# Attention heads in pairs on the two halves of the TensorE array, one pair per two slots of the expert

### Which function is being tuned?

```python
scores = scale * np.matmul(q, k.transpose(0, 1, 3, 2))
scores = np.where(masks[None], scores, -1e9)
attn = np.exp(scores - np.max(scores, axis=-1, keepdims=True))
attn = attn / (np.sum(attn, axis=-1, keepdims=True) + 1e-09)
x = matmul(attn, v)                                   # -> 1152 tokens x 512
p = domain_probs / (domain_probs.sum(-1, keepdims=True) + 1e-09)
for e in range(4):                                    # 512 -> 1024 -> 512
    out += p[:, e:e + 1] * (np.maximum(x @ w1[e], 0.0) @ w2[e])
h = out @ w_in                                        # 512 -> 2048
g = (a0 + a1*h + a2*h**2 + a3*h**3) / (1 + |b0|*|h| + |b1|*h**2 + 1e-6)
return g @ w_out
```

### What was edited?

Scores and value products are issued for both heads of a pair, tile by tile in turn, the first head on one half of the array and the second on the other. The attention part of the loop runs once per two slots of the expert: transposes of both heads, one outer product, both value products, both scores (of the pair after the next), and then the inner and outer product of the second slot. The scores of pairs 0 to 5 run before the expert. The score and the transposed blocks use `ps_a` and `ps_q` in the loop; before it, other banks too. The value products alternate between `ps_b` and a bank of `ps_o`; the orders on ACT, DVE and POOL follow.

```diff
+        def score_bank(u):
+            w, half = divmod(u, 2)
+            if w < FIRST_PAIRS and w % 2:
+                return ps_o[:, half, :]
+            return (ps_a, ps_q)[half]
+        def turned_bank(u):
+            w, half = divmod(u, 2)
+            return ps_h[:, half, :] if w < FIRST_PAIRS else (ps_a, ps_q)[half]
+        def value_bank(w):
+            return ps_o[:, 2, :] if w % 2 else ps_b
...
+            def scores(w):
+                ...
                 for t in range(TILES[kind]):
+                    for half in (0, 1):
+                        buf = qk[kind][half * HD:(half + 1) * HD, pair % 2, :]
+                        last = nc.tensor.matmul(score_bank(2 * w + half)[0:TQ[kind], t * TK[kind]:(t + 1) * TK[kind]],
+                                                buf[:, t * TQ[kind]:(t + 1) * TQ[kind]],
+                                                buf[:, GN + t * step:GN + t * step + TK[kind]],
+                                                start=True, stop=True)
...
+            def values(w):
+                ...
                 for t in range(TILES[kind]):
+                    for half in (0, 1):
+                        last = nc.tensor.matmul(
+                            value_bank(w)[half * HD:(half + 1) * HD, t * TQ[kind]:(t + 1) * TQ[kind]],
+                            vv[kind][0:TK[kind], pair % 2, half, t, :],
+                            pt[0:TK[kind], half, t * TQ[kind]:(t + 1) * TQ[kind]], start=True, stop=True)
...
             for k in range(UNITS - 1):
-                for f in range(FC):
+                for f in range(0, FC, 2):
+                    w = (k + 1) * PAIRS + f // 2
                     inner_product(k, f)
-                    u = (k + 1) * HEADS + f
-                    pe.wait_ge(masked, min(max(u + 2, PURE) if u > HEADS else u + 1, UNITS * HEADS))
-                    turn(u, ps_a)
-                    outer_of_slot(k, f)
-                    values(u)
-                    if u + 2 < UNITS * HEADS:
-                        scores(u + 2, ps_a)
+                    pe.wait_ge(masked, min(2 * w + 4, UNITS * HEADS))
+                    turn(w)
+                    if k or f >= LAG:
+                        outer_of_slot(k, f)
+                    else:
+                        inner_product(k, f + 1)
+                    values(w)
+                    if w + 2 < UNITS * PAIRS:
+                        scores(w + 2)
+                    if k or f >= LAG:
+                        inner_product(k, f + 1)
+                    outer_of_slot(k, f + 1)
...
@@ scalar
+            for w in range(PAIRS):
+                exponentials(2 * w + 2)
+                exponentials(2 * w + 3)
+                if w:
+                    attention_hi(w - 1)
+                take_turned(2 * w)
+                take_turned(2 * w + 1)
+            attention_hi(PAIRS - 1)
             for k in range(UNITS - 1):
-                for f in range(FC):
+                for f in range(0, FC, 2):
...
                     high(k, f)
-                    if u % 2:
-                        attention_hi(u)
+                    take_turned(2 * w)
+                    take_turned(2 * w + 1)
+                    if not (k or f >= LAG):
+                        high(k, f + 1)
+                    if w + 1 < UNITS * PAIRS:
+                        exponentials(2 * w + 2)
+                        exponentials(2 * w + 3)
+                    attention_hi(w)
+                    if k or f >= LAG:
+                        high(k, f + 1)
```

More of the change, by code:

```diff
@@ L33 @@
 LAG = 3
-PURE = HEADS + 2
-W1_STEP = 3
+FIRST_PAIRS = PAIRS
 MASK_AT = (0, PLAIN, HEADS, HEADS + PLAIN)
@@ L298, in _ @@
         def _(pe):
-            def scores(u, bank):
-                g, head = divmod(u, HEADS)
-                kind, pair = kind_of(head), head // 2
+            def scores(w):
+                g, pair = divmod(w, PAIRS)
+                kind = kind_of(2 * pair)
                 pe.wait_ge(qk_in[pair], 16 * (g + 1))
-                buf = qk[kind][head % 2 * HD:(head % 2 + 1) * HD, pair % 2, :]
                 step = TK[1] if kind else TQ[0]
                 for t in range(TILES[kind]):
[L306 to L309, removed]
@@ L311, in turn @@
-            def turn(u, bank):
-                kind = kind_of(u % HEADS)
-                pe.wait_ge(normed, u + 1)
-                for t in range(TILES[kind]):
[L315 to L333, removed]
@@ new lines, in scores @@
+                    for half in (0, 1):
[4 more added lines that the diff above has]
+                                                start=True, stop=True)
+                        if t == TILES[kind] - 1:
+                            last.then_inc(scored, 1)
@@ new lines, in turn @@
+            def turn(w):
+                kind = kind_of(2 * w % HEADS)
+                for u in (2 * w, 2 * w + 1):
+                    pe.wait_ge(normed, u + 1)
+                    for t in range(TILES[kind]):
+                        last = nc.tensor.transpose(turned_bank(u)[0:TK[kind], t * TQ[kind]:(t + 1) * TQ[kind]],
+                                                   soft[0:TQ[kind], u % SOFT, t * TK[kind]:(t + 1) * TK[kind]],
+                                                   ident[0:TQ[kind], 0:TQ[kind]])
+                    last.then_inc(turned, 1)
@@ new lines, in values @@
+            def values(w):
+                g, pair = divmod(w, PAIRS)
+                kind = kind_of(2 * pair)
+                pe.wait_ge(pt_ready, 2 * w + 2)
+                pe.wait_ge(v_in[pair], 16 * (g + 1))
+                if w >= 2:
+                    pe.wait_ge(xa_lo, w - 1)
+                for t in range(TILES[kind]):
+                    for half in (0, 1):
[3 more added lines that the diff above has]
+                            pt[0:TK[kind], half, t * TQ[kind]:(t + 1) * TQ[kind]], start=True, stop=True)
+                        if t == TILES[kind] - 1:
+                            last.then_inc(valued, 1)
@@ L393, in turn_x2 @@
                 last.then_inc(x2_turned, 1)
[L395 to L408, removed]
+            scores(0)
+            scores(1)
+            pe.wait_ge(masked, 2)
+            scores(2)
+            pe.wait_ge(ident_made, 1)
+            turn(0)
+            values(0)
+            pe.wait_ge(masked, 4)
+            scores(3)
+            turn(1)
+            values(1)
+            pe.wait_ge(masked, 6)
+            scores(4)
+            turn(2)
+            values(2)
+            turn(3)
+            pe.wait_ge(masked, 10)
+            scores(5)
+            values(3)
             for k in range(UNITS - 1):
-                for f in range(FC):
+                for f in range(0, FC, 2):
+                    w = (k + 1) * PAIRS + f // 2
                     inner_product(k, f)
-                    u = (k + 1) * HEADS + f
-                    pe.wait_ge(masked, min(max(u + 2, PURE) if u > HEADS else u + 1, UNITS * HEADS))
-                    turn(u, ps_a)
-                    outer_of_slot(k, f)
-                    values(u)
-                    if u + 2 < UNITS * HEADS:
-                        scores(u + 2, ps_a)
+                    pe.wait_ge(masked, min(2 * w + 4, UNITS * HEADS))
[10 more added lines that the diff above has]
+                    outer_of_slot(k, f + 1)
             for k in range(UNITS - 1, len(ITER)):
@@ L440, in exponentials, with take_turned @@
                 last.then_inc(exped, 1)
-            def take_turned(u, bank):
+            def take_turned(u):
                 act.wait_ge(turned, u + 1)
@@ L446, in take_turned, with attention_hi @@
                 n = TK[kind_of(u % HEADS)]
[L447 to L452, removed]
+                nc.scalar.activation(pt[0:n, u % 2, :], turned_bank(u)[0:n, 0:GN], ACT.Copy).then_inc(pt_ready, 1)
+            def attention_hi(w):
+                g, pair = divmod(w, PAIRS)
+                act.wait_ge(valued, 2 * w + 2)
+                nc.scalar.activation(in_token_order(x_hi, pair, g), in_attention_order(value_bank(w), pair), ACT.Copy)\
                     .then_inc(xa_hi, 1)
@@ L479, in _ @@
             nc.scalar.preload_act_table_set("natural_log_exp_and_others")
[L480 to L487, removed]
-            for k in range(UNITS - 1):
-                for f in range(FC):
[L490 to L493, removed]
-                    high(k, f)
-                    if u % 2:
-                        attention_hi(u)
+            exponentials(0)
+            exponentials(1)
+            for w in range(PAIRS):
[6 more added lines that the diff above has]
+            attention_hi(PAIRS - 1)
+            for k in range(UNITS - 1):
+                for f in range(0, FC, 2):
+                    w = (k + 1) * PAIRS + f // 2
+                    high(k, f)
+                    take_turned(2 * w)
[8 more added lines that the diff above has]
+                        high(k, f + 1)
             act.wait_ge(ab_in, 32)
@@ L573, in _, with mask @@
         def _(dve):
```

(78 more changed lines are left out.)

### What does the profiler show before the change?

How to read it: one execution, slowest core, us unless ns; L and a number is a source line. 1 busy time by engine, 2 the same in 40 slices (tenths; PEclk the granted TensorE clock), 3 DMA queues, 4 the chain that set the end, 5 groups by cost and what they waited for, 6 DMA issues and landing times.

```text
span 710.0 us, 9794 instructions
## 1 busy us (share of the span) xinstructions
PE 689.9 (97%) x3716; PEld 612.1 (86%) x3716; DVE 319.2 (45%) x614; ACT 291.4 (41%) x740; POOL 218.5 (31%) x218
## 2 busy tenths in 40 slices
PE   7989899999999999999999999999999999999996
PEld 6778788889999999899999999999898999998984
DVE  6554444522121221212121212223888888888885
ACT  5545254442221112221122221224678776876763
POOL 6644211103222012330023220034452377642212
PEclk9999799999999999999999999999999999999999
DMA  9435211000032000131000240000230000001011
GB/s 309 174 136 163 92 50 46 1 1 1 4 138 97 1 0 1 60 119 59 1 1 0 90 149 0 1 1 35 84 120 1 0 1 1 0 1 46 1 44 45
DMA packets 13078, 36.83 MB, mean 52 GB/s; under 512 B 1832, under 2 KB 2856, under 8 KB 13032
## 3 DMA queue, kind: packets, MB, share of 16 engines
q1 hardware_dynamic: 13032, 36.20, 15.0%
HBM read 33.84 MB, written 2.36 MB: 51 GB/s over the span
## 4 chain that ended last, share of the span: by engine, by line
PE 92%; DVE 3%; ACT 3%; issue 1%; DMA 0%; POOL 0%; POOLq 0%; ACTq 0%
PE ps_h L351 42%; PE ps_o L368 40%; PE ps_a L306 3%; PE ps_b L329 3%; PE ps_a L315 1%; ACT scratch L437 1%; PE ps_o L306 1%; PE ps_o L315 1%; DVE acc L647 0%; DMA scratch<-in_qk_plain 0%; PE ps_a L391 0%; ACT scratch L521 0%; DVE scratch L720 0%; DVE scratch L710 0%; ACT h_hi L546 0%
## 5 line engine op out<-in xcount | busy, mean ns | idle before, releaser
L351 PE MATMUL ps_h<-x_hi,w_hi 128*128 128x384 f32 (+1 forms) x608 | 204.3, 336 | 1.8 <-DVE x_lo L612 1.8
L351 PE MATMUL ps_h<-x_hi,w_lo 128*128 128x384 f32 (+1 forms) x608 | 200.9, 330 | 0.0
L351 PE MATMUL ps_h<-x_lo,w_hi 128*128 128x384 f32 (+1 forms) x608 | 200.2, 329 | 0.0
L632 DVE SCALAR_TENSOR_TENSOR h_lo<-ps_h,h_hi 128x384 fp32r<-128x384 f32 (+1 forms) x104 | 54.8, 527 | 314.3 <-ACT h_hi L460 314.3
L368 PE MATMUL ps_o<-w_hi,h_hi 128*128 128x512 f32 x432 | 171.1, 396 | 7.6 <-POOL h_lo L795 3.2
L368 PE MATMUL ps_o<-w_hi,h_lo 128*128 128x512 f32 x432 | 171.4, 397 | 0.0
L368 PE MATMUL ps_o<-w_lo,h_hi 128*128 128x512 f32 x432 | 170.8, 395 | 0.0
L460 ACT ACTIVATE h_hi<-ps_h 128x384 fp32r<-128x384 f32 (+1 forms) x104 | 48.0, 462 | 253.5 <-PE ps_h L351 253.5
L784 POOL TENSOR_TENSOR w_lo<-raw,w_hi 128x512 fp32r<-128x512 f32 x48 | 61.8, 1289 | 211.6 <-ACT w_hi L465 207.9
L351 PEld LDWEIGHTS ps_h<-x_hi,w_hi 128*128 128x128 f32 x608 | 115.5, 190 | 10.7 <-DVE x_lo L612 2.0
L351 PEld LDWEIGHTS ps_h<-x_lo,w_hi 128*128 128x128 f32 x608 | 115.6, 190 | 5.2
(11 more groups left out here) (70 smaller groups left out, 634.3 us busy)
## 6 DMA issues: line engine op xcount, KB each, us to landing
raw<-in_weights SPq DMA_DIRECT2D x48, 512.0 KB, 3.5
scratch<-in_qk_dil SPq DMA_DIRECT2D x8, 352.0 KB, 3.7
scratch<-in_qk_plain SPq DMA_DIRECT2D x8, 304.0 KB, 3.9
out_t<-acc SPq DMA_DIRECT2D x9, 256.0 KB, 2.1
scratch<-in_v_dil SPq DMA_DIRECT2D x8, 208.0 KB
scratch<-in_v_plain SPq DMA_DIRECT2D x8, 192.0 KB, 3.3
prob<-in_probs SPq DMA_DIRECT2D x1, 18.0 KB, 12.5
a_sb<-in_a SPq DMA_DIRECT2D x1, 2.0 KB, 11.4
```

The source lines that it names most:

```text
L351: last = nc.tensor.matmul(h_of(k, f), w[:, f, dc, :], x, start=dc == 0 and i == 0, stop=dc == DC - 1 and i == 2)
L632: nc.vector.scalar_tensor_tensor(out=h_lo[:, s % RING, 0:n], in0=h_of(k, f), scalar=0.0, in1=h_hi[:, s % RING, 0:n].bitcast(F32), op0=ALU. ...
```

### How long did it take before?

| what | value |
|---|---|
| time, median of 3 runs | 716.79 us (715.17 to 716.95) |
| profiled execution: its own time | 711.82 us |
| profiled execution: span | 710.0 us, granted clock 0.992 |
| PE busy over the span | 689.9 us (97%) |
| ACT, DVE, POOL busy over the span | 291.4, 319.2, 218.5 us |
| first inner product of an expert begins | 33.45 us |
| from 90 to 130 us: PE, ACT, DVE, POOL busy of 40 us | 40.00, 19.19, 17.63, 6.80 us |
| PE's waits from 50 us to 215 us | 0 us of the 8.8 us up to 215 us |
| an `exponentials` call of a plain head (96 x 128 tiles) | 3 x (389 + 189) ns |
| copy of a transposed block out of PSUM, ACT, mean | 411 ns |
| division of a dilated block by its sums, POOL, mean | 877 ns |
| PE, inner product of 12 matmuls at 97.18 us, transpose at 98.72 us, next outer product at 98.94 us | 1.54 us, 0.22 us, 1.56 us to the value product at 100.50 us |

### What was predicted before the run?

PE was taken to bound the kernel, unless a pair's softmax became the longer loop. 9 + 6 + 3 - 2.5 - 1.5 + 1 = 15 us off took 716.8 to 702 us, range 696 to 708.

### What happened to the run time?

Faster: a run takes 3.4% less time than it did.

| | before | after |
|---|---|---|
| median | 715.98 us (4 executions, 707.12 to 716.95) | 689.68 us (4 executions, 689.23 to 690.32) |
| profiled execution: own time | 711.82 us | 689.23 us |
| its span | 710.0 us | 687.4 us |
| first inner product of the expert begins | 33.45 us | 31.33 us |
| PE busy over the span | 689.9 us | 658.7 us |

The ratio after to before is 0.966, 95% interval 0.9582 to 0.9738. The medians differ by 26.3 us, the two profiled executions by only 22.6 us. The first three, on which the prediction was based, all belonged to the long group, and its profiled execution (711.82 us) stands between the two. The changed kernel ran ten times, between 688.4 and 690.3 us.

The account below looks back on a forecast made before the run.

Parts of the forecast that it names:

- The starting time: Whole kernel: the 15 us off were subtracted from 716.8 us, giving 702 us.
- alternation halves the time of scores and values: Loop and its scores moved ahead: pairs at about 0.95 us save 9 us on scores, at 0.8 us 6 us on values.
- The limit of issue: Value products in the loop: their matmuls are shorter and issue may limit them, so a pair takes perhaps 0.8 us.
- The switches between kinds of matmul: PE in the loop: half of the switches go, saving about 3 us.
- The longer chain of the softmax: Loop: about 7.6 us fits PE's 8.1 us for two slots, except first two pairs: about 4 us waits, 1.5 before.
- The prologue: Before the expert: turns ACT-bound (ten exponentials, 19 us, plus copies) and gains only about 1 us.

Follow-up runs that it names:

- a variant that is the same program up to there: Kernel before with the expert probabilities normalised later, behind the second unit's first slot's attention: seven of twelve executions 705.8 to 706.2 us, five 713.8 to 714.5.
- two variants that shorten or remove PE's wait of 1.84 us at the ninth inner product: Kernel before without the two additions of 1e-9: 705.43 us; kernel before with probabilities normalised later: seven executions 705.8 to 706.2 us, five 713.8 to 714.5.

### Why was the prediction wrong?

The main cause of the gain: PE (TensorE) is the bound, and the scores and the value products of two heads now run on the two halves of its array at the same time. A pair of heads costs PE 0.83 to 0.87 us for scores and 0.65 us for values, which is what one head cost before (0.82 to 0.86 and 0.64 us). With both heads put on one half and all else kept, the kernel took 702.2 us; with the halves in use it takes 689.7 us. So the overlap is worth 12.5 us of the measured 26.3 us. Another 8.9 us are, for the most part, a stretch at the lower clock that three of the four compared executions of the kernel before had and the changed kernel has not, and 4.9 us are what grouping two slots gives.

The forecast was 702 us with 696 to 708 us around it; the measured 689.7 us lies outside. Point by point:

- **The starting time was wrong, and this is the step that failed.** The forecast subtracted 15 us from 716.8 us, the median of three executions of the kernel before, and put at nothing what the change does to PE's clock at the start of the expert. The kernel before has two groups of times, 706.7 to 709.1 us (34 of 53 executions) and 715 to 717.2 us (19), and those three were all of the long one, which is bad luck. In a traced long execution (of a variant that is the same program up to there) PE's clock stays at its lower level until about 58 us instead of 36 us; the value products of the fourth slot then begin 8.2 us later. It happens where PE pauses three times for 0.5 us in the first slots of the expert, waiting for a copy on ACT (ScalarE): with these pauses filled by unused matmuls the kernel before took 706.7 to 709.6 us in all of twelve executions, none long. The changed kernel has the long group no more (ten executions from 688.4 to 690.3 us). Its first slots put the inner product of the next chunk where those pauses were, and its trace shows no such wait in the loop; that this is why the long group is gone is likely but was not tested by itself. Against a short execution of before (707.1 us) the change gives 17.4 us. The forecast of 15 us off was near that; taken from the right time it would have said 692 us, and a range as wide would have held the result. There were signs for this: the profiled execution of before took 711.8 us, 5 us less than the median, and had a low stretch of its own from 74.6 to 84.3 us, behind a wait of 1.84 us that the table before leaves out.
- **That alternation halves the time of scores and values was right.** It was read from the prologue of the kernel before, where two heads on different halves happened to overlap. The sizes were too careful: scores of a pair at 0.95 us are 0.87 us or less, values at 0.8 us are 0.65 us. Over the loop the scores gave 18.5 - 10 x 0.85 = 10.0 us (forecast 9) and the values 15.4 - 12 x 0.65 = 7.6 us (forecast 6). The limit of issue that the forecast allowed for the values did not show.
- **The switches between kinds of matmul** were put at 3 us in all. A pair of slots (two chunks of the expert, with one pair of heads) went from 9.64 to 7.86 us, of which scores and values are 1.50 us; the other 0.28 us, twelve times, are 3.4 us.
- **The longer chain of the softmax** was forecast to fit into two slots except in the first pairs, and to cost 4 us. In the trace PE waits for nothing in the loop from 71 us on. Between the first and the twenty-fifth inner product of the expert the gain is 115.3 - 99.8 = 15.6 us (against the 707.1 us execution), so 10.0 + 7.6 + 3.4 - 15.6 = 5.4 us were given back. PE's waits in the loop grew from 3.8 to 6.1 us, and a stretch at the lower clock behind the longest of them, 3.5 us, costs about 2.3 us. The place was right, the cause only in part: beside the latency, an addition of three columns on DVE (VectorE) that takes 0.15 us elsewhere is held for 2.0 us while POOL (GpSimd) works. With all such additions left out the kernel took 685.5 us, 4.2 us less, of which 2.3 us are the lower clock that no longer follows.
- **The prologue** gained 2.2 us, where 1 us was forecast.

With these sizes the forecast's sum is 10.0 + 7.6 + 3.4 + 2.2 - 5.4 = 17.8 us instead of 15 us (the 5.4 us being what is left over, it must come out near the 17.4 us measured). That is 2.8 us; the other 8.5 us of the distance to 26.3 us are the starting time.

Issuing in turn matters less than the pairing itself. With the matmuls issued head by head the kernel took 693.9 us, 4.2 us more; of one head's scores PE then overlaps only the last three matmuls with the next head's. Of the 17.4 us against a short execution, 12.5 us are the overlap (4.2 us of them due to the strict turn), and 4.9 us are what grouping gives net: with no overlap the stretch from the first to the twenty-eighth inner product is still 8.4 us shorter than before, of which 0.6 us per pair of slots is seen in its steady part, and the expert starts 3.1 us later.

What stays open: within the short and within the long executions of the kernel before there are two groups again, 2 us apart (707 and 709 us, 715.4 and 717 us). The granted clock tells them apart: in the 49 executions for which it is on record it is 0.999 or 1.000 in every one of the faster of each two and 0.997 or 0.998 in every one of the slower. In two variants that shorten or remove PE's wait of 1.84 us at the ninth inner product, it is 0.999 or 1.000 in all of 22 executions. So the 2 us look like a shorter low stretch behind that wait, but no trace was taken of such an execution. No trace was taken of a 717 us execution of the unchanged kernel either; the low stretch until 58 us was seen in a 714 us execution of a variant that is the same up to that point. Why one execution keeps the lower clock through the same pauses and another doesn't is not shown.

### What carries over to other kernels?

If matmuls use half of the array's rows or columns and PE is the bound, issue two independent ones in turn, one on each half: here both then cost what one did, 0.65 us for values and 0.86 us for scores. Look at every execution of the kernel before, not only at the median, and at the clock in its trace, before subtracting a gain from it; if its times fall into groups, find out what separates them. When work moves between DVE and POOL, look for instructions of a few columns that take microseconds: taking one out helps only as far as the next one that needs POOL to pause is not behind it.

### What did the runs show of the hardware that was not expected?

- A cast of 512 columns on DVE took 0.39 us when POOL was idle as it started and 4.21 us beside POOL, and an addition of three columns 0.15 and 2.01 us. Beside the cast of 4.21 us POOL's instructions followed each other with no gap, and DVE got no turn at the first three seams, only at the fourth.
- With scores issued head by head, the two halves overlapped by three matmuls, not more: the second head's eight began when the first head had three of its eight left.
- The kernel before had PE's lower clock until about 36 us in two traces, and a program that is the same up to there had it until 58 us in a third, with the same three waits of 0.5 us in all. PE had been busy for all of 10 to 30 us before, on parts of the array, and its matmuls ran at the lower level all that time (six value matmuls 1.15 us from start to the next group, against 0.64 us later). The column of the granted clock said 1.00 there, so the level had to be read from the durations.
- The changed kernel's wait of 3.5 us was followed by 6 us at the lower clock in its profiled execution; a wait of 1.84 us in the kernel before was followed by 9.7 us of it in one execution and by none in another.
